# Attention over one block in full fp32 products with v, tiles masked in pairs, one core of Trainium2

## What was changed

The lead's products with v become one fp32 product per chunk of 128 keys, from `v_raw` itself (now padded to 128 columns, the other head's half zero) and an unsplit copy of the transposed probabilities (`p_lead`); both heads of a pair add into one PSUM bank, and a head's five chunks are issued in three ticks. `x1_hi` and `x1_lo` are taken straight from that bank. The lead's tiles are masked, normalised and turned two to a tick; GpSimd normalises tiles with `t % 3` of 1 or 2. `PROBS` goes from 4 to 6, the dummy products from 8 in most ticks to 1 in each, the lead from 5 to 10 ticks after the last score tile. `COPY_TILES` is empty. In later blocks the order of the ten products with v is all `p_hi` ones first.

```diff
-PROBS = 4
+PROBS = 6
...
+POOL_TILES = [t for t in range(len(TILES)) if JOBS[TILES[t].job].block == 0 and t % 3 in [1, 2]]
+COPY_TILES = [t for t in range(len(TILES)) if JOBS[TILES[t].job].block == 0 and t % 6 in []]
+LEAD_HEADS = 2 * sum(job.block == 0 for job in JOBS)
...
-LEAD = HEAD_TILES + 5
+LEAD = HEAD_TILES + 10
+FIRST_UNITS = [14 + 3 * unit for unit in range(3)]
-START_TICKS = [HEAD_TILES + ahead for ahead in (1, 2, 4)]
+START_TICKS = [HEAD_TILES + ahead for ahead in (1, 5, 7)]
...
-TOP = later(SCORE, 0, 0)
-EXPO = later(TOP, 0, 0)
-MASK = later(EXPO, 0, 0)
+TOP = later(SCORE, 0, 0, (-1, 0))
+EXPO = later(TOP, 0, 0, (1, 0))
+MASK = later(EXPO, 1, 0, (-1, 0))
 SHARE = later(MASK, 1, 0)
 NORM = later(SHARE, 0, 1)
 TURN = later(NORM, 2, 1, (0, 0), (0, 1))
-UPPER = later(TURN, 0, 0)
+UPPER = later(TURN, 1, 0)
 LOWER = later(UPPER, 0, 1)
-VALUE = later_head([LOWER[FINAL_TILE[h]] for h in range(HEADS)], 1, 2)
-CORR = later_head(VALUE, 1, 0)
+VALUE = later_head([LOWER[FINAL_TILE[h]] for h in range(HEADS)], 3, 2)
+CORR = later_head(VALUE, 0, 0)
...
+PIECES = ((0, 1), (2, 3), (4,))
+VALUE_PIECES = [[(h, PIECES[tick - VALUE[h] + 2], slice(0, BLOCKS[0]))
+                 for h in range(LEAD_HEADS - 1) if 0 <= VALUE[h] - tick <= 2] for tick in range(TICKS)]
+VALUE_PIECES[VALUE[LEAD_HEADS - 1] - 1].append((LEAD_HEADS - 1, sum(PIECES, ()), slice(0, 2 * P)))
+VALUE_PIECES[VALUE[LEAD_HEADS - 1]].append((LEAD_HEADS - 1, sum(PIECES, ()), slice(2 * P, BLOCKS[0])))
+SPLIT_V = [2 if h < 2 else VALUE[h - 2] + choose(FINAL_TILE[h-2], 3, 1) for h in range(HEADS)]
...
-        v_raw = [sb(f"v_raw{x}", [P, FULL + 1, D]) for x in range(2)]
+        v_raw = [sb(f"v_raw{x}", [P, FULL + 1, P]) for x in range(2)]
...
+        rest = sb("rest", [P, 4, 512])
+        x_raw, y_out = rest[:, 0:2], rest[:, 2:4]
...
+        p_lead = [store[:].rearrange("p a c -> p (a c)")[:, 0:(FULL + 1) * BLOCKS[0]].rearrange("p (k q) -> p k q", q=BLOCKS[0])
+                  for store in (y_part, rest)]
+
+        def p_lead_of(t):
+            return p_lead[TILES[t].x][:, :, TILES[t].part * P:TILES[t].part * P + P]
...
+            def lead_normalise(t):
+                i = t % PROBS
+                pool.wait_ge(rinv_ready, t + 1)
+                pool.wait_ge(flat_ready, t + 1)
+                nc.gpsimd.tensor_scalar(prob[:, i], prob[:, i], rinv[:, i:i + 1], flat[:, i:i + 1], ALU.mult,
+                                        ALU.add).then_inc(pool_prob_ready, 1)
...
+                if t < HEAD_TILES:
+                    act.wait_ge(turn_ready, t + 1)
+                    h = 2 * TILES[t].job + TILES[t].x
+                    if h >= 2 and t == FIRST_TILE[h]:
+                        act.wait_ge(pv_ready, h - 1)
+                    nc.scalar.activation(p_lead_of(t), turned_as(t, slice(0, P + FULL * P)),
+                                         ACT.Copy).then_inc(p_hi_ready, 1)
+                    return
...
+                if n == 0:
+                    act.wait_ge(pv_ready, 2 * a + 2)
+                    nc.scalar.activation(x1_hi[:, a, 0:BLOCKS[0]], pv[:, 0:BLOCKS[0]], ACT.Copy).then_inc(x1_hi_ready, 1)
+                    return
...
+                    for t in MASK_AT[tick]:
+                        mask(t)
+                    for t in LOWER_AT[tick]:
+                        if t in COPY_TILES:
+                            copy_prob(t)
+                        elif t >= HEAD_TILES:
+                            lower_prob(t)
+                    for t in TOP_AT[tick][:1]:
                         row_maximum(t)
                         threshold(t)
-                    for h in ADD_AT[tick]:
-                        add_halves(h)
                     for t in SHARE_AT[tick]:
                         share(t)
+                    for t in TOP_AT[tick][1:]:
+                        row_maximum(t)
+                        threshold(t)
                     for chunk in CHUNK_AT[tick]:
-                        if chunk >= PAIRS - 1:
-                            lower_x(chunk)
-                    for t in LOWER_AT[tick]:
-                        lower_prob(t)
-                    for t in MASK_AT[tick]:
-                        mask(t)
+                        lower_x(chunk)
...
-                pe.wait_ge(prob_ready, t + 1)
+                wait_normal(pe, t)
                 if t:
-                    pe.wait_ge(p_lo_ready, t)
+                    wait_turned(pe, t - 1)
...
+            def piece_times_v(h, chunks, columns):
+
+                x = h % 2
+                if chunks[0] == 0:
+                    wait_turned(pe, FIRST_TILE[h] + (columns.stop - 1) // P)
+                    wait_turned(pe, FIRST_TILE[h] + max(0, (columns.stop - 1) // P - 1))
+                    wait_turned(pe, FIRST_TILE[h] + max(0, (columns.stop - 1) // P - 2))
+                    pe.wait_ge(v_loaded[x], 16 * (h // 2) + 16)
+                    if x == 0 and h:
+                        pe.wait_ge(x1_ready, h // 2)
+                for j in chunks:
+                    rows = slice(0, P if j < FULL else REM)
+                    last = nc.tensor.matmul(pv[:, columns], v_raw[x][rows, j], p_lead[x][rows, (j + 1) % (FULL + 1), columns],
+                                            start=(x == 0 and j == 0), stop=(x == 1 and j == FULL and columns.stop == BLOCKS[0]))
+                if j == FULL and columns.stop == BLOCKS[0]:
+                    last.then_inc(pv_ready, 1)
...
+                    if 0 < tick < START_TICKS[0]:
+                        keep_busy(1)
+                    for h, chunks, columns in VALUE_PIECES[tick]:
+                        piece_times_v(h, chunks, columns)
+                    for h in VALUE_AT[tick]:
+                        if h >= LEAD_HEADS:
+                            times_v(h)
+                    if 0 < tick < START_TICKS[0]:
+                        keep_busy(0)
...
-                    if 0 < tick < START_TICKS[0] and not VALUE_AT[tick]:
-                        keep_busy(5)
...
-                    if 0 < tick < START_TICKS[0] and not VALUE_AT[tick]:
-                        keep_busy(3)
```

More of the change, by code:

```diff
@@ L143 @@
 SPLIT_QK = [0 if h < 2 else SCORE[FINAL_TILE[h - 2]] + choose(FINAL_TILE[h-2], 1, 0) for h in range(HEADS)]
-SPLIT_V = [1 if h < 2 else VALUE[h - 2] + choose(FINAL_TILE[h-2], 2, 1) for h in range(HEADS)]
+PIECES = ((0, 1), (2, 3), (4,))
[4 more added lines that the diff above has]
+SPLIT_V = [2 if h < 2 else VALUE[h - 2] + choose(FINAL_TILE[h-2], 3, 1) for h in range(HEADS)]
 def at_ticks(series):
@@ L223, in build @@
         corr = sb("corr", [P, SPAN])
-        x_raw = sb("x_raw", [P, 2, 512])
+        rest = sb("rest", [P, 4, 512])
+        x_raw, y_out = rest[:, 0:2], rest[:, 2:4]
         x1_hi = sb("x1_hi", [P, DC, 512], F32R)
@@ L235, in build @@
         y_part = sb("y_part", [P, DC, 512])
-        y_out = sb("y_out", [P, 2, 512])
         tau_loaded = sem("tau_loaded")
@@ L266, in build @@
         prob_ready = sem("prob_ready")
+        copied = sem("copied")
+        pool_prob_ready = sem("pool_prob_ready")
         turn_ready = sem("turn_ready")
@@ L274, in build @@
         x1_ready = sem("x1_ready")
-        lead_x1 = sem("lead_x1")
         x2_hi_ready = sem("x2_hi_ready")
@@ L293, in build, with wait_turned, wait_normal @@
         turned = turned_banks[:].rearrange("p b c -> p (b c)")[:, 512 - P:1024]
+        def wait_turned(engine, t):
+            if t in COPY_TILES:
+                engine.wait_ge(copied, COPY_TILES.index(t) + 1)
+            elif t < HEAD_TILES:
+                engine.wait_ge(p_hi_ready, t + 1 - sum(c < t for c in COPY_TILES))
+            else:
+                engine.wait_ge(p_lo_ready, t + 1 - HEAD_TILES)
+        def wait_normal(engine, t):
+            if t in POOL_TILES:
+                engine.wait_ge(pool_prob_ready, POOL_TILES.index(t) + 1)
+            else:
+                engine.wait_ge(prob_ready, t + 1 - sum(p < t for p in POOL_TILES))
         def bank_of(group):
@@ L343, in load_v @@
                 job, x = JOBS[h // 2], h % 2
-                if h >= 2:
-                    sp.wait_ge(v_lo_ready, h - 1)
-                sp.dma_start(v_raw[x][:], v_in[job.batch, 2 * job.pair + x]).then_inc(v_loaded[x], 16)
+                if h >= LEAD_HEADS + 2:
+                    sp.wait_ge(v_lo_ready, h - LEAD_HEADS - 1)
+                elif h >= 2:
+                    sp.wait_ge(pv_ready, h - 1)
+                sp.dma_start(v_raw[x][:, :, v_hi_at[x]], v_in[job.batch, 2 * job.pair + x]).then_inc(v_loaded[x], 16)
             def load_unit(unit):
@@ L364, in _ @@
                         load_qk(h + 2)
+                for h in range(2, LEAD_HEADS + 2):
+                    if tick == VALUE[h - 2] + 1:
+                        load_v(h)
                 for h in SPLIT_V_AT[tick]:
-                    if h + 2 < HEADS:
+                    if LEAD_HEADS <= h < HEADS - 2:
                         load_v(h + 2)
@@ L408, in lower_v @@
                 x = h % 2
```

(134 more changed lines are left out.)

## What the kernel has to compute

```python
# q, k, v: (4, 8, 576, 64) fp32; x becomes (2304, 512)
scores = (q @ k.T) / 8
thresh = max(scores, -1) - tau                    # tau = 0.02
scores = where(scores >= thresh, scores, -1e9)
scores = scores - max(scores, -1)
attn = exp(scores); attn = attn / (sum(attn, -1) + 1e-9)
x = (attn @ v)                                    # heads side by side
h = x @ w_in;  g = h * clip(h + 3, 0, 6) / 6;  x = g @ w_out      # 512 -> 2048 -> 512
h = x @ w_in2; r = maximum(h, 0); g = r * r;   y = g @ w_out2
```

## Where the time went without the edit

| | |
|---|---|
| median of 3 runs | 1100.96 us (1100.47 to 1101.03) |
| the profiled execution's own time | 1101.04 us |
| its span | 1099.2 us |
| TensorE busy | 1081.9 us (98%) |
| ScalarE busy | 778.6 us (71%) |
| VectorE busy | 719.1 us (65%) |
| GpSimd busy | 674.3 us (61%) |
| granted TensorE clock | full in every slice |
| copy `p_hi<-turned`, 128x640, ScalarE | mean 706 ns |
| dummy products (L882) in the lead, 128x512 | 136 of them |
| one tile's five transposes, first started at 46.00 us, the product behind them at 46.46 us | 0.46 us |

### Profiler output for the unedited kernel

The page is one execution under the profiler, slowest core; times in us unless marked ns, Lnnn a source line. Parts: engine busy times, 40 slices in busy tenths (PEclk is TensorE's granted clock), DMA queues, the critical chain, the costliest instruction groups (busy, mean ns, idle before and its releaser), DMA issues.

```text
span 1099.2 us, 18390 instructions
## 1 busy us (share of the span) xinstructions
PE 1081.9 (98%) x5920; PEld 960.0 (87%) x5920; DVE 719.1 (65%) x1757; ACT 778.6 (71%) x1370; POOL 674.3 (61%) x831
## 2 busy tenths in 40 slices
PE   7998999999999999999999999999999999999998
PEld 6888999999888888888888888888888888899998
DVE  6986778877576877683758676755666766433422
ACT  6997797978677878684858786866676766455543
POOL 4667677777566567665565666664655554466564
PEclk9999999999999999999999999999999999999999
DMA  4224443554534444435333344343433222344442
GB/s 152 68 63 136 138 133 111 153 153 134 152 105 119 112 117 120 129 107 148 111 109 121 110 113 118 114 142 112 117 110 104 81 80 74 111 136 126 127 128 88
DMA packets 76848, 128.62 MB, mean 117 GB/s; under 512 B 8656, under 2 KB 26064, under 8 KB 76752
## 3 DMA queue, kind: packets, MB, share of 16 engines
q1 hardware_dynamic: 76464, 127.24, 39.9%
q10 hardware_dynamic: 288, 0.20, 0.1%
HBM read 122.68 MB, written 4.72 MB: 116 GB/s over the span
## 4 chain that ended last, share of the span: by engine, by line
PE 92%; DVE 4%; ACT 2%; issue 1%; POOL 1%; DMA 0%; SPq 0%; ACTq 0%; DVEq 0%; POOLq 0%
PE bank L838 23%; PE bank L840 23%; PE bank L839 23%; PE scores L803 7%; PE turned L815 5%; PE pv L832 3%; PE pv L833 3%; PE bank L882 2%; PE turned L813 1%; DVE top L628 1%; DVE prob L643 1%; PE pv L830 1%; DMA k_raw<-k_in 0%; PE bank L803 0%; PE pv L827 0%
## 5 line engine op out<-in xcount | busy, mean ns | idle before, releaser
L416 POOL TENSOR_TENSOR w_lo<-w_raw,w_hi 128x512 fp32r<-128x512 f32 x320 | 413.2, 1295 | 188.3 <-ACT w_hi L498 183.6
L838 PE MATMUL bank<-x_hi,w_hi 128*128 128x512 f32 (+1 forms) x640 | 239.4, 374 | 1.5 <-DVE g_lo L704 0.6
L838 PE MATMUL bank<-g_hi,w_hi 128*128 128x512 f32 (+1 forms) x640 | 238.2, 372 | 0.1
L498 ACT ACTIVATE w_hi<-w_raw 128x512 fp32r<-128x512 f32 x320 | 199.7, 625 | 53.2 <-PE bank L840 53.1
L840 PE MATMUL bank<-x_hi,w_lo 128*128 128x512 f32 (+1 forms) x640 | 236.0, 369 | 0.0
L839 PE MATMUL bank<-x_lo,w_hi 128*128 128x512 f32 (+1 forms) x640 | 235.9, 369 | 0.0
L840 PE MATMUL bank<-g_hi,w_lo 128*128 128x512 f32 (+1 forms) x640 | 235.9, 369 | 0.0
L839 PE MATMUL bank<-g_lo,w_hi 128*128 128x512 f32 (+1 forms) x640 | 235.6, 368 | 0.0
L628 DVE TENSOR_REDUCE top<-scores 128x1 f32<-128x576 f32 x132 | 99.9, 757 | 107.2 <-PE scores L803 106.0
L520 ACT ACTIVATE p_hi<-turned 128x640 fp32r<-128x640 f32 x144 | 101.7, 706 | 74.6 <-PE turned L815 72.5
L504 ACT ACTIVATE prob<-scores,edge 128x576 f32<-128x576 f32 x132 | 97.8, 741 | 66.5 <-DVE edge L636 65.5
(11 more groups left out here) (74 smaller groups left out, 1736.1 us busy)
## 6 DMA issues: line engine op xcount, KB each, us to landing
w_raw<-weights SPq DMA_DIRECT2D x320, 256.0 KB, 2.7
k_raw<-k_in SPq DMA_DIRECT2D x64, 288.0 KB, 2.8
v_raw<-v_in SPq DMA_DIRECT2D x64, 160.0 KB, 2.2
yT<-y_out SPq DMA_DIRECT2D x12, 256.0 KB, 3.2
q_raw<-q_in SPq DMA_DIRECT2D x15, 192.0 KB, 2.9
q_raw<-q_in SPq DMA_DIRECT2D x16, 160.0 KB, 2.9
q_raw<-q_in SPq DMA_DIRECT2D x16, 128.0 KB, 2.8
q_raw<-q_in SPq DMA_DIRECT2D x16, 96.0 KB, 2.7
```

What stands on the lines that cost most here:

```text
L416: nc.gpsimd.tensor_tensor(w_lo[:, slot], w_raw[:, slot], f32(w_hi[:, slot]), ALU.subtract).then_inc(w_lo_ready, 1)
L498: nc.scalar.activation(w_hi[:, slot], w_raw[:, slot], ACT.Copy).then_inc(w_hi_ready, 1)
L838: nc.tensor.matmul(out, w_hi[:, slot, i], moving_hi, start=first, stop=False)
```

## A guess before measuring

TensorE was taken to bound the first block's tiles: 6 us saved there, 2 given back for pv, 1.5 gained at the start and 3 in the tail, together 8.5 us, giving 1092.5; range 1083 to 1105.

## On the chip

Change in run time: +2.5%.

The changed kernel takes 1128.66 us (median of 4 runs, 1126.76 to 1130.45) against 1100.83 us before: a ratio of 1.0253, 95% interval 1.0241 to 1.0266. It is 27.8 us slower. The forecast was 1092.5.

What follows compares the result with a forecast made beforehand.

Steps and rivals of the forecast that it cites:

- TensorE becomes the new limit: First block's attention tiles: TensorE sets the pace, a pair takes 4.9 to 6.1 us, likeliest 5.6, against 6.1; saves 6 us.
- The 1.84 us of dummy products: First block's tiles: 1.84 of a tile's 3.04 us on TensorE are dummies, leaving about 1.2 us beside v.
- 1.1 us hole in TensorE's time: Per pair of tiles, one turn waits for the other's copy, about 1.1 us in TensorE's sum.
- ScalarE and VectorE fall to about 2.1 to 2.2 us of work a tile: First block's tiles: each engine falls from 2.8-2.9 to about 2.1-2.2 us a tile.
- GpSimd's normalisation at most 1.44 us: First block: 1.44 us for 128x576 by its nearest row; GpSimd comes to about 2.5 us a tile.
- fp32 products between 1.4 and 3.2 us a head: First block's products with v: at least 1.4 us a head, up to 3.2 allowed; 0.9 to 2.1 us a pair.
- Nothing on the clock: First block: the prediction gave no cost for a lower TensorE clock with fewer dummy products.
- Start 1.5 us and tail 3 us gained: First scores no longer wait behind v on GpSimd, 1.5 us; last score to last x chunk gains 3 us.
- Up to 2 us given back in waits for the shared pv bank: Between pairs of heads in the first block: four waits for the pv bank may cost 2 us.
- Blocks after it don't change.: Blocks after the first are bound by TensorE and keep their time.
- The strongest way to slower: First block: products over 4 us a head, full waits for turned bank and pv; pair 6.6 us, kernel 1105; no chance given.
- paired copies could hold up ScalarE: First block: copies made in pairs could delay ScalarE; no size or chance given.

## Review

### Why the prediction was wrong

The forecast was 1092.5 us and the measured time 1128.66. The main cause is that the change turns two tiles in the same tick through the single PSUM buffer `turned`. (A turn is a tile's five transposes on TensorE; ScalarE then copies the result out.) The second turn waits on TensorE for ScalarE's copy of the first, the next scores stand behind it on TensorE and the next exponentials behind the copies on ScalarE, and the next pair cannot start without them. Each pair of tiles makes that trip serially, 8.53 us instead of 6.06. With the odd tiles' turns put one tick later, and with them only their copies and every second head's products with v, the pair takes 5.36 us and the kernel 1094.10 us, against 1128.66 with the turns in pairs: 34.6 us. It is not the moved products: at the full clock, and with three products with v issued in the same order, a pair of tiles takes 7.56 us with paired turns and 5.01 with the turns apart. Nor is it mainly the clock, which came back with the pace: against the paired kernel with the clock held full by more dummy products (1122.94 us) it is still 28.8 us.

**"TensorE becomes the new limit", with a pair at 5.6 us from a sum of TensorE's work and one wait.** This is the step that failed. The sum took it that all that lies on other engines is overlapped. Its total was about right where the overlap does happen: with the turns apart the pair takes 5.36 us and TensorE is busy 51.0 of 55 us. (One reading in it was loose. The 1.84 us of dummy products stand in two ticks of three, so they are not to be taken off every tile's 3.04 us; scores and transposes are 0.53 and 0.55 us a tile, 2.2 a pair and not 2.4.) In the changed kernel the overlap does not happen. One round of the loop in the chain of waits, 7.93 us at the full clock, also holds VectorE's row maximum, threshold and mask (0.77 + 0.21 + 0.74 us) and ScalarE's copy (0.71), and TensorE idles through them. The wait for the copy was priced as a 1.1 us hole in TensorE's time; its real price is that it ties the three engines' queues together. At the full clock that makes 7.80 us a pair.

**ScalarE and VectorE fall to about 2.1 to 2.2 us of work a tile.** ScalarE did, and VectorE fell further: 27.3 and 23.3 of 55 us busy, at a tile every 4.3 us, are 2.1 and 1.8 us a tile. Taking load off engines does not help when the loop runs through each of them in turn.

**GpSimd's normalisation at most 1.44 us.** It takes 0.83 us on 128x576 and has no piece in the round of the loop from 66.65 to 74.58 us. With all of it left on GpSimd and only the turns moved, the kernel is faster than before. The Trainium skill, "GPSIMD Engine Reference", section 3.1, gives about 1.8 cycles per element at 1.2 GHz as the best case, a tight loop without data-dependent branching; for 576 elements that is an estimate of 0.86 us, and the trace agrees (0.83).

**fp32 products between 1.4 and 3.2 us a head.** They take a little more than the upper bound: in the chain of waits at the full clock two products of 128x128 by 384 columns take 1.29 us, and the fifth, with 64 rows, 0.84 by itself, so a head takes 3.4. The Trainium skill, "FP8 and Floating Point Precision", section "TensorE Precision Notes", says that true fp32 takes four passes through the array. By that rule 4 x 384 columns at 2.4 GHz are an estimate of 0.64 us, and the trace agrees (0.645). In the kernel before, a head's ten split products took 2.15 us (25.26 to 27.41 in the chain of waits). The dearer products are not what makes the kernel slow: they are all there at 1094.10 us.

**Nothing on the clock.** The change cuts the dummy products from eight in most ticks to one, and the prediction put the clock at nothing. From 18 to 73 us the view's mean fell from 1.00 to 0.91, and up to 33 us, where the view says full, two scores products took 0.82 to 0.85 us, as at the lower level, against 0.51 from 39.51 us on. With dummies put back where TensorE waits for the copy, the clock is 1.00 throughout and the kernel takes 1122.94 us, so the clock cost 5.7 us of the 27.8, net of those dummies. Of the other 22, 15.6 us are the nine pairs at 7.80 us instead of 6.06, and the rest lies mostly behind the last scores. The same cut made alone in the kernel before brought the clock to 0.88 and cost 5.7 us too (1106.50 against 1100.76).

**Start 1.5 us and tail 3 us gained.** Neither came. The scores of tile 5 start at 21.46 us against 21.10, since the paired turns hold up the first tiles as well (the second turn at 20.56 us waits 2.29 for a copy); with the turns apart they start at 18.05. From the last scores to the first gate (ScalarE's first step of the feed-forward part) the time grew from 18.87 to 23.26 us, and with the turns apart it is still 23.5. The tail's products with v take 9.4 us in the chain of waits, against 4.3 before: they are dearer, and more of them are left for the tail. Behind them a load of v, issued when the last head is done (116.98 us), holds ScalarE for 1.96 us ahead of the gate. No run altered the tail alone, so how it divides is read from the trace.

**Up to 2 us given back in waits for the shared pv bank.** From 18 to 100 us TensorE has no wait ahead of a product with v in the changed kernel, so this term came to nothing.

**"Blocks after it don't change."** Nearly: 2.3 us more are lost between the first gate and the first store of block 0, and 1.4 us come back later. The loss goes with a load of weights that starts behind the loads of v, at 121.82 us, and takes 3.83 us: ScalarE waits 2.34 us for it, and the second gate starts 5.05 us after the first, against 2.23 before.

**The strongest way to slower: a pair at 6.6 us, 1105.** It named the right wait, the one for the single `turned` buffer, and gave it too little: it added the waits in full to TensorE's sum with products of over 4 us a head, while the products took 3.4 and the waits make a loop of 8.53 us a pair. The prediction also named, without a price, that paired copies could hold up ScalarE. They do: with both scores of a pair issued first, an exponential stands behind both copies and the masks wait for exponentials 34.9 us.

Two other explanations were tried. That VectorE's order (second row maximum ahead of the first mask) makes the loop: with the order turned round the kernel takes 1127.37 us. That the second scores' place on TensorE makes it: with both scores issued first, 1123.77 us. Each is a link, and each cut alone let the chain close through the next one, while the serial piece turn, copy, turn stayed.

### What to carry to other kernels

Where work of in-order engines is regrouped, follow one item through all its engines and back to where the next item starts: that round trip, when it is longer than the largest sum of busy times on one engine, is the period, and a buffer that holds one item makes it serial when two items are put into one tick. When a profile shows every engine well under full and the same wait once per period, look in the chain of waits for the shortest repeating piece and cut at the one-deep buffer; cutting at another link tends to move the wait. Dummy products that keep TensorE's clock up are part of the price when they are removed, so time them by themselves, and check the granted clock against the length of a product whose shape repeats.

### What the runs showed of the hardware

- A granted clock of 0.88 on average in a stretch where TensorE is busy 42 of 55 us: seven dummy products fewer in most ticks cost 5.7 us in a kernel where ScalarE and VectorE are busy 50 of 55 us with them. TensorE's longest wait in that stretch is 1.6 us.
- The view of the granted clock can say 1.00 where products run at the lower level: in the changed kernel two scores products at 33.33 us take 0.85 us, at 39.51 us 0.51.
- A true fp32 product of 128x128 by 384 columns takes 0.645 us from one to the next at the full clock, against 0.174 us for an fp32r one of the same size, and shows as two instructions in the trace. With 64 rows, alone between other work, it takes 0.84 us. An fp32 transpose of 128 columns takes 0.11 us from one to the next.
- GpSimd multiplies and adds by two per-partition scalars over 128x576 in 0.83 us, while its subtraction of two tensors of that size takes 1.41 us in the same kernel.
